# First tile's q, k and v in arrays of their own, and other items for the second tile's attention and the turns' weights

**Profiler page.** How to read it: one execution, slowest core, us unless ns; L and a number is a source line. 1 busy time by engine, 2 the same in 40 slices (tenths; PEclk the granted TensorE clock), 3 DMA queues, 4 the chain that set the end, 5 groups by cost and what they waited for, 6 DMA issues and landing times. The chain is left out here.

```text
span 1146.7 us, 23794 instructions
## 1 busy us (share of the span) xinstructions
PE 1101.9 (96%) x9504; PEld 976.8 (85%) x9504; DVE 766.0 (67%) x1440; ACT 499.4 (44%) x1225; POOL 115.3 (10%) x132
## 2 busy tenths in 40 slices
PE   5799999999998999999998999999997999999998
PEld 4688888888887999899987889998986899999997
DVE  5777676776777676667677666566576766676664
ACT  5555455555445434334345334344354434333332
POOL 1440000000034200000033300000014200000000
PEclk9899999999999999999998999999998999999999
DMA  9344344443032331131132310011022321321211
GB/s 313 142 167 162 122 161 130 155 145 136 39 116 73 143 111 38 74 111 43 68 129 74 129 74 38 38 74 38 37 92 74 129 74 38 111 82 37 104 66 46
DMA packets 32126, 112.74 MB, mean 98 GB/s; under 512 B 3472, under 2 KB 7696, under 8 KB 25104
## 3 DMA queue, kind: packets, MB, share of 16 engines
q1 hardware_dynamic: 31728, 111.16, 27.4%
q10 hardware_dynamic: 288, 0.07, 0.0%
HBM read 79.76 MB, written 31.46 MB: 97 GB/s over the span
## 5 line engine op out<-in xcount | busy, mean ns | idle before, releaser
L452 PE MATMUL h_ps<-x_hi,up_hi 128*128 128x256 f32 x1344 | 388.6, 289 | 20.9 <-ACT t_sb L598 10.1
L454 PE MATMUL h_ps<-x_hi,up_lo 128*128 128x256 f32 x1344 | 382.1, 284 | 0.0
L453 PE MATMUL h_ps<-x_lo,up_hi 128*128 128x256 f32 x1344 | 381.9, 284 | 0.0
L452 PEld LDWEIGHTS h_ps<-x_hi,up_hi 128*128 128x128 f32 x1344 | 257.7, 192 | 53.1 <-ACT t_sb L598 12.8
L453 PEld LDWEIGHTS h_ps<-x_lo,up_hi 128*128 128x128 f32 x1344 | 258.0, 192 | 16.6
L454 PEld LDWEIGHTS h_ps<-x_hi,up_lo 128*128 128x128 f32 x1344 | 257.7, 192 | 0.0
L471 PE MATMUL acc_ps<-g_hi,down_hi 128*128 128x512 f32 x384 | 154.0, 401 | 0.5 <-DVE g_lo L800 0.5
L472 PE MATMUL acc_ps<-g_lo,down_hi 128*128 128x512 f32 x384 | 152.5, 397 | 0.0
L475 PE MATMUL acc_ps<-down_hi,g_hi 128*128 128x512 f32 x384 | 151.8, 395 | 0.0
L476 PE MATMUL acc_ps<-down_lo,g_hi 128*128 128x512 f32 x384 | 151.8, 395 | 0.0
L473 PE MATMUL acc_ps<-g_hi,down_lo 128*128 128x512 f32 x384 | 150.5, 392 | 0.0
(11 more groups left out here) (95 smaller groups left out, 1624.5 us busy)
## 6 DMA issues: line engine op xcount, KB each, us to landing
qkv_sb<-qkv_in SPq DMA_DIRECT2D x80, 320.0 KB, 4.2
x_raw<-x_scratch SPq DMA_DIRECT2D x18, 1024.0 KB, 4.9
part_scratch<-y SPq DMA_DIRECT2D x12, 1024.0 KB, 3.8
y<-part_scratch SPq DMA_DIRECT2D x12, 1024.0 KB, 4.8
in_raw<-w_up_in SPq DMA_DIRECT2D x16, 512.0 KB, 3.6
out_raw<-w_down_in SPq DMA_DIRECT2D x16, 512.0 KB, 3.7
x_scratch<-x_raw SPq DMA_DIRECT2D x6, 1024.0 KB, 7.8
x_scratch<-y SPq DMA_DIRECT2D x6, 1024.0 KB, 3.9
```

The source lines that it names most:

```text
L452: pe.matmul(h, wh, xh, start=(k == 0 and prod in OPENS), stop=False, skip_group_check=True)
L453: pe.matmul(h, wh, xl, start=False, stop=False, skip_group_check=True)
L454: mm = pe.matmul(h, wl, xh, start=False, stop=(k == 1), skip_group_check=True)
```

**Timings so far.**

| what | before |
|---|---|
| time, median of 3 runs | 1148.98 us (1148.58 to 1149.12) |
| profiled execution: its own time, its span | 1148.44 us, 1146.7 us |
| TensorE matmul busy | 1101.9 us (96%) |
| VectorE, ScalarE, GpSimd busy | 766.0, 499.4, 115.3 us |
| mean granted TensorE clock | 0.988 |
| moved by DMA | 112.74 MB, mean 98 GB/s |

**Reference program.**

```python
# q, k, v: (4, 8, 768, 64); mem_k, mem_v: (4, 8, 8, 64)
for c in range(S // 32):                       # chunks of 32 queries
    k_full = concat(mem_k, k[c*32-16 : c*32+32+8])   # clipped at the ends
    v_full = concat(mem_v, v[same rows])
    scores = q_c @ k_full.T / sqrt(64); scores -= max(scores)
    a = exp(scores);  a /= sum(a) + 1e-9
    out[c] = a @ v_full
x = out.transpose(0, 2, 1, 3).reshape(3072, 512)
h = x @ moe_w_in;   r = maximum(h, 0);  x = (s * r * r + b) @ moe_w_out      # w_in 512 x 2048, w_out 2048 x 512
h = x @ moe2_w_in;  out = (h - tanh(h)) @ moe2_w_out
```

**Patch.** The first tile's q and k of a quad come as one array and one transfer, its v as another; before, each unit of a quad was a transfer. The homes of the four quads in SBUF differ, and so does the order of the first transfers, `out_raw` last, and of the first tile's work on ScalarE (all exponentials, then the copies) and VectorE. The second tile's quads have their own items (`S_AT` scores, `N_AT` normalisation, `T_AT` transpose, `C_AT` context, under key 1), as have its sums and splits. In the turns, and there alone, `in_at` and `out_at` name other items.

```diff
-PERIOD = 13
-S_AFTER = {PERIOD * v: v for v in range(QUADS)}
-T_AFTER = {PERIOD * v + 9: v for v in range(QUADS)}
-C_AFTER = {PERIOD * v + 11: v for v in range(QUADS)}
...
+S_AT = {1: (6, 21, 32, 43), None: (0, 13, 26, 39)}
+N_AT = {1: (13, 27, 38, 49), None: (6, 19, 32, 45)}
+T_AT = {1: (18, 29, 40, 51), None: (9, 22, 35, 48)}
+C_AT = {1: (20, 31, 42, 53), None: (11, 24, 37, 50)}
+X_SUM_AT = {1: {33: (5,), 55: (6,), 56: (7,), 58: (4,)}, None: {27: (5,), 52: (6,), 53: (7,), 56: (4,)}}
...
+X_HI_SECOND = {47: (1,), 56: (6,), 57: (2,), 58: (7,), 59: (5,), 61: (4,), 63: (3,)}
+X_LO_SECOND = {48: (1,), 57: (6,), 58: (2,), 59: (7,), 61: (5,), 63: (4,), 65: (3,)}
...
         def in_at(w):
-            return (0, 6, 17, 32)[w] if w < DUETS else turn_of(w) + (20, 34, 46, 66)[w % DUETS]
+            return (0, 6, 17, 32)[w] if w < DUETS else turn_of(w) + (20, 38, 66, 86)[w % DUETS]

         def out_at(w):
-            return (5, 20, 35, 50)[w] if w < DUETS else turn_of(w) + (31, 52, 70, 88)[w % DUETS]
+            return (5, 20, 35, 50)[w] if w < DUETS else turn_of(w) + (36, 58, 83, 98)[w % DUETS]
...
+        def first_homes(v):
+            flat = qkv_sb[:].rearrange("p n c -> p (n c)")
+            qk = (flat[:, 0:G * QK_COLS], flat[:, G * QK_COLS:2 * G * QK_COLS],
+                  y[:].rearrange("p k t -> p (k t)")[:, 0:G * QK_COLS],
+                  t_sb[:].rearrange("p a f t -> p (a f t)")[:, 0:G * QK_COLS])[v]
+            val = (flat[:, 2 * G * QK_COLS:2 * G * QK_COLS + G * V_COLS], flat[:, 2 * G * QK_COLS + G * V_COLS:8 * UNIT_COLS],
+                   x_sum[:, 1:3].rearrange("p s k t -> p (s k t)"), out_raw[:].rearrange("p f d -> p (f d)"))[v]
+            return qk, val
...
             def load_first_qk(v):
-                for g in range(G):
-                    sp.dma_start(unit_home(0, v, g)[:, 0:Q_COLS + K_COLS], qkv_in[0, v * G + g, :, 0:Q_COLS + K_COLS])\
-                        .then_inc(quad_load(0, v)[0], 16)
+                sp.dma_start(first_homes(v)[0], qk_first[v]).then_inc(first_qk_loaded[v], 16)

             def load_first_v(v):
-                for g in range(G):
-                    sp.dma_start(unit_home(0, v, g)[:, Q_COLS + K_COLS:UNIT_COLS],
-                                 qkv_in[0, v * G + g, :, Q_COLS + K_COLS:UNIT_COLS]).then_inc(first_v_loaded[v], 16)
+                sp.dma_start(first_homes(v)[1], v_first[v]).then_inc(first_v_loaded[v], 16)
...
             def load_out(w):
+                if w == 0:
+                    sp.wait_ge(context_ready, QUADS)
...
             for v in range(QUADS):
                 load_first_qk(v)
+            load_first_v(0)
             load_in(0)
-            for v in range(QUADS):
+            for v in range(1, QUADS):
                 load_first_v(v)
+            load_quad(1, 0)
+            load_in(1)
+            load_quad(1, 1)
             load_out(0)
-            load_quad(1, 0)
-            load_quad(1, 1)
-            load_in(1)
             store_x1(0)
...
-            for v in range(2):
+            for v in range(QUADS):
                 for c in range(4):
                     quad_exp(0, v, c)
-            for c in range(4):
-                quad_exp(0, 2, c)
             quad_copy(0, 0)
             x_his(0, 1)
-            for c in range(4):
-                quad_exp(0, 3, c)
             in_his(0, 0)
+            quad_copy(0, 1)
             in_his(0, 1)
-            quad_copy(0, 1)
             quad_copy(0, 2)
...
             quad_peak(0, 0)
             quad_peak(0, 1)
+            quad_norm(0, 0)
             quad_peak(0, 2)
-            quad_norm(0, 0)
             quad_peak(0, 3)
...
             quad_turned_copy(0, 1)
-            x_los(0, 1)
             quad_norm(0, 3)
             quad_turned_copy(0, 2)
+            x_los(0, 1)
             in_los(0, 0)
+            quad_turned_copy(0, 3)
+            x_sums(0, 5)
             in_los(0, 1)
-            x_sums(0, 5)
-            quad_turned_copy(0, 3)
```

More of the change, by code:

```diff
@@ L39 @@
 Q_COLS, K_COLS, V_COLS = CHUNKS * CHUNK, CHUNKS * KEYS, CHUNKS * HDIM
-UNIT_COLS = Q_COLS + K_COLS + V_COLS
+QK_COLS = Q_COLS + K_COLS
+UNIT_COLS = QK_COLS + V_COLS
 ORDER = (1, 6, 2, 7, 5, 4, 3)
@@ L76, with build @@
 assert PAIRS == KD and G == 4 and 2 * KEYS == P and 2 * HALF == D and ITEMS == 15
-def build(nc, qkv_in, ident_in, sb_in, w_in, w_out, out):
+def build(nc, qk_first, v_first, qkv_in, ident_in, sb_in, w_in, w_out, out):
     def dram(name):
@@ L134, in build @@
         quad_loaded = [sem("quad_loaded_even"), sem("quad_loaded_odd")]
-        spare_loaded = [sem("spare_loaded2"), sem("spare_loaded3")]
+        first_qk_loaded = [sem(f"first_qk_loaded{v}") for v in range(QUADS)]
         first_v_loaded = [sem(f"first_v_loaded{v}") for v in range(QUADS)]
@@ L216, in attended, with items, due @@
             return tile_of(n) + 1 if n < N_PASS - DUETS else None
+        def items(table, A):
+            return table.get(A, table[None])
+        def due(table, A, at, after=0):
+            return [v for v in range(QUADS) if A is not None and items(table, A)[v] + after == at]
         def unit_home(A, v, g):
[L219 to L223, removed]
@@ L226, in quad_load @@
         def quad_load(A, v):
             if A == 0:
-                return (quad_loaded[0], quad_loaded[1], *spare_loaded)[v], 1
-            return quad_loaded[v % 2], 2 * (A - 1) + v // 2 + 2
+                return first_qk_loaded[v], 16
+            return quad_loaded[v % 2], 64 * (2 * (A - 1) + v // 2 + 1)
         def unit_parts(A, v, g):
-            home = unit_home(A, v, g)
-            q = home[:, 0:Q_COLS].rearrange("p (c n) -> p c n", c=CHUNKS)
-            k = home[:, Q_COLS:Q_COLS + K_COLS].rearrange("p (c n) -> p c n", c=CHUNKS)
@@ L235, in unit_parts @@
-            val = home[:, Q_COLS + K_COLS:UNIT_COLS].rearrange("p (c n) -> p c n", c=CHUNKS)
-            return q, k, val
+            if A == 0:
+                qk, val = first_homes(v)
+                qk, val = qk[:, g * QK_COLS:(g + 1) * QK_COLS], val[:, g * V_COLS:(g + 1) * V_COLS]
+            else:
+                home = unit_home(A, v, g)
+                qk, val = home[:, 0:QK_COLS], home[:, QK_COLS:UNIT_COLS]
+            q = qk[:, 0:Q_COLS].rearrange("p (c n) -> p c n", c=CHUNKS)
@@ L238, in attention_banks @@
+            k = qk[:, Q_COLS:QK_COLS].rearrange("p (c n) -> p c n", c=CHUNKS)
+            return q, k, val.rearrange("p (c n) -> p c n", c=CHUNKS)
         def attention_banks(A, v):
@@ L272, in x_count, with x_work @@
             return 7 * g + (ORDER if g else FIRST_ORDER).index(prod) + 1
-        def x_work(table, n, i):
+        def x_work(n, i, table, second_table):
             g, at = n // DUETS, ITEMS * (n % DUETS) + i
@@ L277, in x_work @@
                 return g, table[at + ITEMS * DUETS]
-            if g + 1 < PASSES * TILES and at in table:
-                return g + 1, table[at]
+            if g + 1 < PASSES * TILES:
+                return g + 1, (table if g else second_table).get(at, ())
             return g, ()
@@ L289, in load_quad @@
                 n = QUADS * (A - 1) + v
-                sp.wait_ge(context_ready, n + 1 if n < 2 else n + 3)
+                sp.wait_ge(context_ready, 2 if n < 2 else n + 3)
                 for g in range(G):
-                    sp.dma_start(unit_home(A, v, g), qkv_in[A, v * G + g]).then_inc(loaded, 16)
+                    sp.dma_start(unit_home(A, v, g), qkv_in[A - 1, v * G + g]).then_inc(loaded, 16)
             def load_first_qk(v):
-                for g in range(G):
-                    sp.dma_start(unit_home(0, v, g)[:, 0:Q_COLS + K_COLS], qkv_in[0, v * G + g, :, 0:Q_COLS + K_COLS])\
-                        .then_inc(quad_load(0, v)[0], 16)
+                sp.dma_start(first_homes(v)[0], qk_first[v]).then_inc(first_qk_loaded[v], 16)
             def load_first_v(v):
-                for g in range(G):
-                    sp.dma_start(unit_home(0, v, g)[:, Q_COLS + K_COLS:UNIT_COLS],
-                                 qkv_in[0, v * G + g, :, Q_COLS + K_COLS:UNIT_COLS]).then_inc(first_v_loaded[v], 16)
+                sp.dma_start(first_homes(v)[1], v_first[v]).then_inc(first_v_loaded[v], 16)
             def load_in(w):
@@ L364, in _ @@
                     if A is not None:
-                        if at in QUAD_LOAD_AT:
-                            v = QUAD_LOAD_AT[at]
+                        for v in due(C_AT, A, at, 2):
                             if v < 2:
@@ L370, in _ @@
                                 load_quad(A + 1, v - 2)
-                        if at == X_STORE_AT:
+                        if at == X_STORE_AT + 3:
                             store_x1(A)
@@ L384, in quad_scores @@
                 loaded, count = quad_load(A, v)
-                pe.wait_ge(loaded, 64 * count)
+                pe.wait_ge(loaded, count)
                 if A > 0:
@@ L407, in quad_context @@
                 if A == 0:
-                    pe.wait_ge(first_v_loaded[v], 64)
```

(30 more changed lines are left out.)

**Forecast.** The prediction took TensorE to bound the kernel, busy 96% of the span. Its terms summed as 19 (turns) + 4 (second tile) + 2 (start) = 25 us, so 1124 us, range 1114 to 1136 us.

**Outcome.** Faster: a run takes 2.2% less time than it did.

| what | before | after |
|---|---|---|
| time, median | 1148.78 us (4 runs, 1146.42 to 1149.12) | 1122.89 us (4 runs, 1122.38 to 1124.83) |
| ratio, 95% interval | | 0.9782 (0.9771 to 0.9793) |
| span of the profiled execution | 1146.7 us | 1121.5 us |
| mean granted TensorE clock | 0.988 | 0.997 |

A forecast was written before the change was run, and what follows sets the result against it.

The forecast's parts named there:

- The turns: Three weight turns: 15 us of stalls plus estimated 7 us of clock, less 3 us new waits, 19 us faster.
- the new waits feared near the 1 MB loads: Slower (0.03): turns' later second and third sets collide with 1 MB loads, each turn keeping a 4 to 6 us stall.
- The second tile: Second tile's first quad: starting it at item 6, its context at item 20, among down products wins 4 us.
- The first tile: First scores' wait for q and k: fewer transfers about 1 us, exponentials ahead of copies about 1 us; counted 2 us.
- The late down weights: At the start: `out_raw`, now loaded last behind three megabytes, may take back some of the gain; no separate size.

**Why the sum was right and one of its terms was not.**

**The main cause: at each of the three weight turns ScalarE no longer reaches the third set of up weights before GpSimd has summed it.** The kernel went from 1148.78 to 1122.89 us. Against a marker in each of the 96 steps, the changed kernel is level with the old one (0.02 us) at step 22, just before the first turn, and gains 8.3, 8.3 and 8.6 us in the three turns, 25.2 us in all. Before, the set (the third of four, which the forecast called the second) came due at item 46 of the turn, seven items behind its load; ScalarE stood 4.4 us for the sums in the first turn, and so did the work queued behind it, until TensorE stood 4.3 us. Now, in the first turn, the conversion starts 6.6 us behind the end of the sums. With everything of the change but the turns' items, the kernel took 1148.67 us, no faster than before; with the turns' items of the up weights alone it took 1128.59 us. ScalarE held back ready work because it takes its instructions in program order. The Trainium skill, PSUM — Partial Sum Buffer, section Engine vs sequencer instructions, says that the queues of ScalarE, VectorE and GpSimd are strict first in, first out, and the trace agrees: in the third turn the last input of a `g_hi` conversion was ready at 867.4 us, the conversion began at 872.35, right behind the late `up_hi` of 871.39, and VectorE had stood 5.2 us for it.

**The turns, forecast 19 us, measured 25.2: the mechanism right, the term mis-sized.** The forecast took 15 us of stalls and an estimated 7 us of clock off the path and gave 3 us back for new waits. TensorE's idle time in the turns was 18.1 us before and is 1.3 us after, so the small waits around the three long ones went as well, and the new waits feared near the 1 MB loads are not there. The lost clock was about 8.6 us before and is nil after. That the third set's lateness is the cause, and that the other items matter too, was shown by dose: the third set moved by four items alone gave 8.0 us (one run), the up weights' items alone 20.3, the down weights' items alone about 1 (one run, within the scatter), and both together 25.2. The up weights' items were not taken apart further: the second set moved by four items with them and the fourth by twenty, but before the change ScalarE waited 1.2 us for the second in the first turn and never for the fourth. The remaining 5 us or so belong to the pair: with the up items alone ScalarE waited 1.7, 1.8 and 2.0 us for the late load of the fourth down weights, one wait a turn; in the changed kernel one 0.4 us wait is left.

**The second tile, forecast 4 us faster, measured 1.9 us slower: the step that failed.** The forecast saw a 3.4 us wait for `probsT` (the transposed attention weights) and a half clock behind it in the first step. The change put the last part of the second tile's first quad (a pair of heads) among down products, which the first step lacks, and the forecast counted the wait and some of the clock as won. The wait did fall to 1.1 us at most. Beside the changed kernel with that part alone undone, step 0 ran 6.3 us shorter, but steps 1 to 4 became 8.3 us longer. TensorE's idle time fell from 8.9 to 5.0 us in step 0 and rose from 1.4 to 5.5 us in steps 1 to 4: the waiting was moved and not won. With that part undone the kernel took 1120.81 us, 2.1 us less than the changed one, although its wait for `probsT` was back at 4.6 us, and it kept its lead of 2.0 us from step 0 to the first turn. An account that fits is that step 0, without down products, waits for ScalarE and VectorE anyway, so that the quad had been using time that was free, and now stands in steps that are full. It isn't shown: the items of all four quads, the sums and the splits were moved together, and the 2.0 us over these steps are mostly busy time and only 0.2 us idle time.

**The first tile, forecast 2 us, measured 2.0.** With one transfer for each quad's q and k the first scores started at 5.2 us in place of 6.5, and step 0 came 2.17 us earlier. How much of that the exponentials ahead of the copies gave was not measured alone. With the second tile's items left alone, the lead was 2.14 us at step 0 and 2.13 at step 22.

**The late down weights, forecast as a thing that may take back some of the start.** ScalarE did stand 3.7 us for `out_raw` in step 0, and TensorE 3.2 us for the weights behind it. It looked like the thief of the start's gain; with the conversion two items later those waits fell to 0.8 and 1.9 us, and the kernel took 1122.60 us, within the scatter of 1122.89. A wait in a stage with slack behind it is not a cost of its size.

So the total was right by luck: the forecast of 25 us met 25.9 because 6 us too little at the turns and 6 us too much at the second tile cancelled.

**What to carry to other kernels.**

Mark one instruction that comes once a step and subtract its start times between two kernels: the lead shows where time was won and where it was given back, which sums of waits do not. First compare two traces that share a stretch of program, for the scatter (here up to 1 us). Before moving work away from a long wait, ask whether the bounding engine would stand idle in that stage anyway, and what the work will push aside where it goes: here a wait of 3.4 us fell to 1.1 us and the kernel lost about 2 us. A conversion on an in-order engine belongs no earlier than its load, the sums before it and some slack, and its neighbours must be moved with it, or the next late item takes over the stall.

**What the runs showed of the hardware.**

TensorE's granted clock fell behind a single wait of 4.2 to 6.5 us, to the lower of its levels (1.2 of 2.4 GHz, 0.50 in the windows) for part of the time after it: the turns' means were 0.97, 0.92 and 0.93. With nearly the same idle time in the first turn (5.5 us where 5.7 stood), broken up into waits of 2.5 us at most when the third set alone was moved by four items, the clock stayed at 1.00 in all three turns, and that kernel won 8.0 us in the turns. But this is one run, and the length of the longest wait alone doesn't decide it. With only the down weights' items moved, the longest wait was 3.3 us in the first turn and 2.5 us in the second, and the clock fell in the second and not in the first:

```profile
335.00:385.00 50.00, 43.74 (x264) 37.71 (x263) 36.65 (x56) 24.95 (x42) 23.50 (x25) 1.00 0.35 125
...
590.00:635.00 45.00, 39.50 (x229) 33.76 (x228) 34.25 (x53) 22.29 (x39) 19.66 (x20) 0.96 0.31 112
```

The Trainium skill, TensorE: Matmul & The Clock Gate, section What's actually happening, says that the throttled state is the default and that activity releases it; the trace of the kernel before agrees, in that at each turn the low clock follows the long wait and ends while TensorE works. In the three turns of the kernel before, the clock column lost about 8.6 us beside 18.1 us of idle time.

The start of a trace needs care. In the changed kernel, matmuls of 256 columns begin 0.21 us apart from 28.1 to 34.6 us, as they do at 0.50 later on, and 0.12 us apart from 35.7 us on. So TensorE ran at the lower level in that stretch, although the clock column of the window shows 1.00:

```profile
28.00:35.00 7.00, 5.87 (x24) 5.08 (x24) 4.14 (x6) 3.31 (x7) 3.38 (x4) 1.00 0.91 293
...
34.41 0.41 PE L464 MATMUL h_ps<-x_lo,up_hi 128*128 128x256 f32 x1
34.62 0.41 PE L465 MATMUL h_ps<-x_hi,up_lo 128*128 128x256 f32 x1
...
35.93 0.28 PE L464 MATMUL h_ps<-x_lo,up_hi 128*128 128x256 f32 x1
36.05 0.28 PE L465 MATMUL h_ps<-x_hi,up_lo 128*128 128x256 f32 x1
```

In the kernel before, the same change of spacing comes at 38.4 us. The mean granted clocks of 0.988 and 0.997 therefore leave this slow stretch out, and a mean over the first step is too high.
